# Handover from a recurrence to routed experts: reordered last step, a first routing written apart, names in blocks of 64

### Which function is being tuned?

```python
for t in range(S):
    cur = einsum('bhd,bhe->bhde', u[None] * kt, vt)
    y[:, :, t] = einsum('bhd,bhde->bhe', rt, state + cur)
    state = wt[..., None] * state + einsum('bhd,bhe->bhde', kt, vt)
logits = x @ w_gate                      # 3072 x 8
for idx in argsort(-logits.flatten()):   # token, expert
    if assigned[tok] < 0 and counts[e] < cap:
        assigned[tok] = e; counts[e] += 1
out[mask] = maximum(x[mask] @ w1[e], 0) @ w2[e]      # for each expert, F = 1024
h = out @ w_in                                       # F = 2048
result = (h * clip(h + 3, 0, 6) / 6) @ w_out
```

### What does the change do?

In the last step of the recurrence the scores come ahead of the pick, the last y has a PSUM bank of its own, and the extremes of the earlier logits are taken after the last mask. The first routing has code of its own: unequal parts of the compare, pairs and singles counted apart, the subtraction between them, and the two `names` products on GpSimd. In every routing the limit of a token's expert is taken once, in place of a test over all places, and names are made of 64 columns in 6 blocks in place of 128 columns in 3. In the first gather each tile has a semaphore, and TensorE transposes tile by tile. `w_out` is allocated earlier.

```diff
-        ktT_ps, y_ps, dS_ps, x_ps = ps[:, 2], ps[:, 3], bank(4, D), bank(5, PICK)
+        ktT_ps, dS_ps, x_ps = ps[:, 2], bank(4, D), bank(5, PICK)
+        y_of = [ps[:, 3]] * (STEPS - 1) + [ps[:, 4]]
...
             def choose_first():
                 choose_copied(slice(0, STEPS - 3))
+
+            def ends_before():
                 before = logits[:, 0:STEPS - 3, :].rearrange("p t e -> p (t e)")
...
+                    if n == STEPS - 1:
+                        ends_before()
...
-                if old and (now or not prev):
+                final = bool(now) and now[0] == STEPS - 1
+                if old and (now or not prev) and not final:
                     pick(old[0], old[1], now)
...
+                if final:
+                    pick(old[0], old[1], now)
                 if prev:
                     n, b, c = prev
+                    y_ps = y_of[n]
                     pe.wait_ge(state_ready, n + 1)
-                    wait(pe, xT_ready, n)
+                    if n < STEPS - 1:
+                        wait(pe, xT_ready, n)
+                    else:
+                        pe.wait_ge(total_ready, STEPS - B)
+                        pe.wait_ge(row_copied, STEPS)
...
+            def name_first():
+                over_block = [128, TILES, BLOCKS]
+                pool.wait_ge(first_block, 1)
+                pool.tensor_tensor(names[:, :, 0, :], at_block[:, :, :], tile_no[:, :].unsqueeze(2).to_broadcast(over_block),
+                                   ALU.mult).then_inc(first_names, 1)
+                pool.tensor_scalar(names[:, :, 1, :], at_block[:, :, :], part_no[:, 0:1], None, ALU.mult).then_inc(first_names, 1)
...
-                gather(t)
+                gather(t, first_rows[t])
...
+            def limits(e):
+
+                link(dve.tensor_tensor(open_logits[:, :, :], choice[:, :, :], tile_wide(limit[:, :]), ALU.mult))
+                link(dve.tensor_reduce(own_limit[:, :], open_logits[:, :, :], AX.X, ALU.add))
...
+            def leave(e):
+
                 link(dve.scalar_tensor_tensor(not_run[:, :], not_run[:, :], pick[:, 0:1], not_run[:, :], ALU.not_equal, ALU.mult))
...
                 link(dve.tensor_tensor(flat(place), flat(upto), W, ALU.add))
-                link(dve.tensor_tensor(flat(got), flat(place), ect(limit[:, :]), ALU.is_lt))
-                link(dve.tensor_tensor(flat(got), flat(got), flat(cand), ALU.mult))
-                link(dve.tensor_tensor(flat(place), flat(place), flat(got), ALU.mult))
+                link(dve.tensor_tensor(flat(place), flat(place), flat(cand), ALU.mult))
                 link(dve.tensor_reduce(slot_add[:, :], place[:, :, :, :].rearrange("p e c t -> p t (e c)"), AX.X, ALU.add))
-                link(dve.tensor_tensor(slot[:, :], slot[:, :], slot_add[:, :], ALU.add))
+                link(dve.tensor_tensor(held[:, :], slot_add[:, :], own_limit[:, :], ALU.is_lt))
+                link(dve.tensor_tensor(held[:, :], held[:, :], slot_add[:, :], ALU.mult))
+                link(dve.tensor_tensor(slot[:, :], slot[:, :], held[:, :], ALU.add))
...
-                link(dve.tensor_scalar(slot_q[:, :], slot_i[:, :], 127, None, ALU.bitwise_and))
-                link(dve.tensor_scalar(slot_t[:, :], slot_i[:, :], 7, None, ALU.logical_shift_right))
+                link(dve.tensor_scalar(slot_q[:, :], slot_i[:, :], Q - 1, None, ALU.bitwise_and))
                 link(dve.tensor_copy(q_f[:, :], slot_q[:, :]))
-                link(dve.tensor_copy(t_f[:, :], slot_t[:, :]))
...
+                link(dve.scalar_tensor_tensor(block_f[:, :], slot[:, :], pick_base[:, 0:1], q_f[:, :], ALU.subtract, ALU.subtract))
...
-                shape = [128, TILES // 2, 128]
-                dve.tensor_tensor(at_q[:, tiles, :], to_127[:, :].unsqueeze(1).to_broadcast(shape),
+                shape = [128, TILES // 2, Q]
+                dve.tensor_tensor(at_q[:, tiles, :], to_Q[:, :].unsqueeze(1).to_broadcast(shape),
                                   q_f[:, tiles].unsqueeze(2).to_broadcast(shape), ALU.is_equal).then_inc(names_ready, 1)
...
+            def first_full(r):
+                dve.wait_ge(pairs_counted, r + 1)
+                link(dve.tensor_tensor(rest[:, :], need[J:2 * J, :], counts[r][J:2 * J, E:2 * E], ALU.subtract))
+                dve.wait_ge(counted, r + 1)
+                link(dve.tensor_tensor(full_of[:, :], counts[r][0:J, 0:E], rest[:, :], ALU.is_ge))
+                dve.tensor_reduce(full[0:J, :], full_of[:, :], AX.X, ALU.max).then_inc(full_ready, 1)
...
             for r in range(ROUNDS):
-                find_full(-1, r)
+                first_cuts(r)
+                first_full(r)
+                if r < 2:
+                    own_limits(-1, r == 1)
                 narrow(-1, r)
...
             name_q(-1, 0)
             name_q(-1, 1)
+            leave(-1)
             split(-1, 0)
             take_ids(-1)
...
                     if g == CHOOSE_AT + 2:
                         cut(e + 1, 0)
+                        limits(e + 1)
...
-                    last = pe.matmul(ids_ps, at_q[:, t, :], names[:, t, :, :].rearrange("p c t -> p (c t)"),
-                                     start=(t == 0), stop=(t == TILES - 1))
+                    for side in range(SIDES):
+                        last = pe.matmul(ids_ps[side * Q:side * Q + Q, :], at_q[:, t, :], names[:, t, :, side * ET:side * ET + ET],
+                                         start=(t == 0), stop=(t == TILES - 1), skip_group_check=True)
...
+            def count_first(r):
+                pe.wait_ge(above_ready, 2 * r + 1)
+                for t in range(PAIRED.start, PAIRED.stop, 2):
...
+                last.then_inc(pairs_counted, 1)
+                for t in range(SINGLE.start, TILES):
...
-            transpose_x(-1)
+            for t in range(ET):
+                pe.wait_ge(first_rows[t], 16)
+                for k in range(KC):
+                    last = pe.transpose(feat[k][:, t * PT:(t + 1) * PT], rows[:, t, k * 128:(k + 1) * 128], ident[:, :])
+                    if t == ET - 1:
+                        last.then_inc(xT_ready, 1)
```

More of the change, by code:

```diff
@@ L34 @@
 CAP = N // E
+H1, H2 = F1 // 128, F2 // 128
 PICK = 2 * D + E
@@ L63, in __init__ @@
         self.raw = ctx.enter_context(nc.sbuf_tensor("raw", [128, 2, PART], F32))
+        self.w_out = [ctx.enter_context(nc.sbuf_tensor("w_out" + n, [128, H2, DM], F32R)) for n in ("_hi", "_lo")]
         self.w_in = [ctx.enter_context(nc.sbuf_tensor("w_in" + n, [128, KC * F2], F32R)) for n in ("_hi", "_lo")]
@@ L344, in copy_xT @@
                 act.wait_ge(y_ready, n + 1)
-                act.activation(xT[:, b % 2], y_ps, ACT.Copy).then_inc(xT_ready, 1)
+                act.activation(xT[:, b % 2], y_of[n], ACT.Copy).then_inc(xT_ready, 1)
             def step(stage):
@@ L480 @@
 J = 64
+Q = 64
+SIDES = PT // Q
+BLOCKS = CAP // Q
 ROUNDS = 5
@@ L483 @@
 BASE = 4096
-H1, H2 = F1 // 128, F2 // 128
 MIDS = H1 + H2
@@ L497 @@
 EARLY = len(SPLIT_AT)
+PAIRED, SINGLE = slice(0, 16), slice(16, TILES)
+LINKS = 58
 class Tables:
@@ L508, in __init__ @@
         self.fill, self.limit = sb("fill", [128, E]), sb("limit", [128, E])
-        self.to_127, self.tile_no = sb("to_127", [128, 128], BF16), sb("tile_no", [128, TILES])
-        self.part_no, self.third_no = sb("part_no", [128, 1]), sb("third_no", [128, ET])
+        self.to_Q, self.tile_no = sb("to_Q", [128, Q], BF16), sb("tile_no", [128, TILES])
+        self.part_no, self.block_at = sb("part_no", [128, 1]), sb("block_at", [128, BLOCKS])
         self.open_logits, self.choice = sb("open_logits", [128, TILES, E]), sb("choice", [128, TILES, E], BF16)
@@ L532, in set @@
         pool.iota(self.limit[:, :], [[CAP, E]], base=BASE + CAP, channel_multiplier=0, **iota)
-        pool.iota(self.to_127[:, :], [[1, 128]], base=0, channel_multiplier=0, **iota)
+        pool.iota(self.to_Q[:, :], [[1, Q]], base=0, channel_multiplier=0, **iota)
         pool.iota(self.tile_no[:, :], [[1, CHUNKS], [CHUNKS, B]], base=0, channel_multiplier=0, **iota)
-        pool.iota(self.third_no[:, :], [[1, ET]], base=0, channel_multiplier=0, **iota)
+        pool.iota(self.block_at[:, :], [[Q, SIDES], [PT, ET]], base=0, channel_multiplier=0, **iota)
         pool.iota(self.part_no[:, :], [[0, 1]], base=0, channel_multiplier=1, **iota)
@@ L579, in experts @@
         w_in = [x[:, :].rearrange("p (k f) -> p k f", k=KC) for x in weights.w_in]
-        w_out = pair("w_out", [128, H2, DM])
+        w_out = weights.w_out
         w1, w2 = pair("w1", [128, KC, F1]), pair("w2", [128, H1, DM])
@@ L593, in experts @@
         rank, one_to_J, not_run, fill, limit = tables.rank, tables.one_to_J, tables.not_run, tables.fill, tables.limit
-        to_127, tile_no, part_no, from_p, ones = tables.to_127, tables.tile_no, tables.part_no, tables.from_p, tables.ones
+        to_Q, tile_no, part_no, from_p, ones = tables.to_Q, tables.tile_no, tables.part_no, tables.from_p, tables.ones
```

(123 more changed lines are left out.)

### What does the profiler show before the change?

One profiled execution on the slowest core, in us unless ns is written; L12 is line 12 of the kernel. 1 busy time (PEld: TensorE's weight loads), 2 busy tenths in 40 slices (PEclk: granted clock), 3 DMA queues, 4 the chain that ended last, 5 costly groups with the idle time before them and its releaser, 6 DMA issues.

```text
span 844.7 us, 17496 instructions
## 1 busy us (share of the span) xinstructions
PE 791.2 (94%) x6242; PEld 754.6 (89%) x6242; DVE 590.7 (70%) x1125; ACT 354.2 (42%) x783; POOL 290.9 (34%) x305
## 2 busy tenths in 40 slices
PE   5999999239999999999999999999999999999996
PEld 4999987128899999999999999999999999999996
DVE  7999998787688658756866676677667766873211
ACT  4888886014434333423352334234423432343332
POOL 4344442002455313611351245035403531362133
PEclk9999999559999999999999999999999999999998
DMA  8566661024223101300230032012201210131000
GB/s 303 204 239 229 232 236 62 19 79 154 71 76 103 53 0 50 121 35 0 74 102 28 0 107 88 9 50 72 83 0 50 88 67 0 50 102 54 1 1 29
DMA packets 22407, 70.15 MB, mean 83 GB/s; under 512 B 2912, under 2 KB 9312, under 8 KB 22368
## 3 DMA queue, kind: packets, MB, share of 16 engines
q1 hardware_dynamic: 19296, 60.18, 20.5%
q0 software_dynamic: 3072, 9.44, 3.4%
HBM read 60.17 MB, written 9.44 MB: 82 GB/s over the span
## 4 chain that ended last, share of the span: by engine, by line
PE 73%; DVE 6%; issue 1%; POOL 1%; DMA 0%; ACT 0%; POOLq 0%; DVEq 0%; ACTq 0%
PE ps L1082 24%; PE ps L1086 23%; PE ps L1083 23%; PE ps L1043 1%; DVE at_q L844 1%; PE ps L1074 1%; DVE at_q L933 1%; PE ps L1065 0%; DMA rows<-x_rows,gather_ids 0%; DVE got L902 0%; POOL out L744 0%; POOL act_lo L730 0%; POOL w_out_lo L708 0%; DVE slot_add L905 0%; DVE cuts L841 0%
## 5 line engine op out<-in xcount | busy, mean ns | idle before, releaser
L730 POOL TENSOR_TENSOR act_lo<-gate,act_hi 128x384 fp32r<-128x384 f32 x128 | 152.7, 1193 | 348.4 <-ACT act_hi L799 348.1
L794 ACT ACTIVATE gate<-ps,three 128x384 f32<-128x384 f32 x128 | 74.5, 582 | 229.3 <-PE ps L1086 184.6
L1000 DVE SCALAR_TENSOR_TENSOR gate<-gate,ps 128x384 f32<-128x384 f32 x128 | 70.5, 552 | 95.8 <-ACT gate L794 93.1
L1082 PE MATMUL ps<-yT_hi,w_in_hi 128*128 128x384 f32 x384 | 133.4, 347 | 0.8 <-DVE gate L1000 0.8
L1082 PE MATMUL ps<-w_out_hi,act_hi 128*128 128x384 f32 x384 | 129.8, 338 | 0.0
L1083 PE MATMUL ps<-yT_hi,w_in_lo 128*128 128x384 f32 x384 | 129.4, 337 | 0.0
L1083 PE MATMUL ps<-w_out_lo,act_hi 128*128 128x384 f32 x384 | 128.5, 335 | 0.0
L1086 PE MATMUL ps<-yT_lo,w_in_hi 128*128 128x384 f32 x384 | 88.5, 338 | 0.0
L1086 PE MATMUL ps<-w_out_hi,act_lo 128*128 128x384 f32 x384 | 88.2, 337 | 0.1
L780 ACT ACTIVATE act_hi<-ps 128x384 fp32r<-128x384 f32 x64 | 31.5, 492 | 134.1 <-PE ps L1086 133.1
L984 DVE SCALAR_TENSOR_TENSOR act_lo<-ps,act_hi 128x384 fp32r<-128x384 f32 x64 | 35.5, 555 | 72.6 <-ACT act_hi L780 72.6
(11 more groups left out here) (182 smaller groups left out, 1547.6 us busy)
## 6 DMA issues: line engine op xcount, KB each, us to landing
raw<-in_w SPq DMA_DIRECT2D x48, 512.0 KB, 3.3
attn_wrk<-in_wrk SPq DMA_DIRECT2D x24, 770.5 KB, 4.5
attn_v<-in_v SPq DMA_DIRECT2D x24, 192.0 KB, 4.5
x_rows<-attn_x SPq DMA_DIRECT2D x24, 192.0 KB, 1.9
raw<-in_w_in SPq DMA_DIRECT2D x6, 512.0 KB, 5.3
raw<-in_w_out SPq DMA_DIRECT2D x6, 512.0 KB, 3.7
rows<-x_rows,gather_ids POOLq DMA_INDIRECT x24, 3.1
out<-rows,scatter_ids POOLq DMA_INDIRECT x24, 2.6
```

The costliest lines, as they stand in the source:

```text
L730: pool.tensor_tensor(act[1][:, (H1 + g) % 3, :], gate[:, g % 2, :], act[0][:, (H1 + g) % 3, :].bitcast(F32), ALU.subtract).then_inc(g_lo, 1)
L794: act_.activation(gate[:, g % 2, :], mid[g % 2], ACT.Relu, bias=three[:, 0:1]).then_inc(gate_relu, 1)
L1000: dve.scalar_tensor_tensor(gate[:, g % 2, :], gate[:, g % 2, :], 6.0, mid[g % 2], ALU.min, ALU.mult).then_inc(gate_ready, 1)
L1082: pe.matmul(out_, weights_hi, data_hi, start=start, stop=False)
```

### How fast was the old version?

| what | value |
|---|---|
| time, median of 3 runs | 847.43 us (847.37 to 847.79) |
| the profiled execution's own time | 846.4 us |
| its span | 844.7 us |
| TensorE matmul busy | 791.2 us (94%) |
| VectorE busy | 590.7 us (70%) |
| GpSimd busy | 290.9 us (34%) |
| last scores begin | 139.74 us |
| first compare of the first routing (L844) begins | 153.04 us |
| first row ids (L938) begin | 186.37 us |
| first expert's first matmul (L1082) begins | 195.51 us |

### Did it help?

The edit hardly moved the run time (+0.39%).

The changed kernel took 850.93 us (median of 6 runs, 849.62 to 851.98) against 847.61 us for the kernel before (6 runs): a ratio of 1.0039, with an interval of 1.0024 to 1.0054. It is slower by 3.3 us. The profiled execution took 849.62 us, its span is 847.9 us, against 844.7 us before.

What follows compares the result with a forecast made beforehand. TensorE (94% busy) was taken to bound most of the span, but at the handover to wait for a serial VectorE chain. 847.4 - 4.9 - 0.4 + 2.1 was given as 844.3 us, between 842.2 and 846.7.

Steps and rivals of the forecast that it cites:

- a shorter handover: From the recurrence to the first expert, TensorE mostly waits for a serial VectorE chain; this stretch ends about 4.9 us earlier.
- a wait that would go: One group of names products had waited 0.47 us for the table; 0.4 us credited.
- more names products: Seven later routings each send 48 products of 64 columns instead of 24; 0.3 us each taken, 2.1 us given back.
- falling into slack: Two more VectorE links an expert, 0.7 us, were to cost nothing.
- The end of the recurrence: State product's 0.79 us wait and 1.11 us pick step aside, three reductions leave the mask's way: about 1.2 us earlier.
- the transposes tile by tile: Most of 1.20 us of nine transposes falls before the last gather lands; ScalarE's copies still pace, so 0.4 us.
- The five rounds: First routing: one subtraction per round moves under the count, 0.15 us five times, less 0.2 for limits: 0.5 us.
- From the expert found to the row ids: First routing: shorter passes 0.55 us, names on GpSimd with a shift and cast gone 0.7, halved 0/1 table 1.6.
- The way in which it was said to end on the other side: 27 ns floor costs 4.5 us, lower TensorE clock in first expert's first passes about 2: 849.2 us; no separate chance.

### Why was the prediction wrong?

The prediction was 844.3 us, between 842.2 and 846.7 (its own sum gives 844.2); the kernel took 850.93. It expected 4.9 us from a shorter handover and 0.4 from a wait that would go, 2.1 us back for more names products, and nothing else.

**The main cause: the wait at the end of every expert.** The change takes the limit of each token's expert with two VectorE instructions (0.35 us each) inside seven of the eight experts. The prediction put them at nothing, as falling into slack. That is the step that failed: they stand ahead of a weight split and the last gate, where 0.77 us of slack was left, and move that gate by 1.20 us. TensorE loses 0.54 us in each of seven experts, 3.8 us. With these two instructions one step earlier, where VectorE had been waiting, the kernel took 848.07 us and its ratio to the kernel before fell from 1.0039 to 0.9994, by the same 3.8 us. This alone undoes the loss of the change. The prediction gave no reading of the slack. VectorE is 70% busy over the span, but the slack that counts is that between the last activations (`act_hi`) and TensorE's arrival at them, and the timeline before (ready at 760.32, reached at 761.09 us) would have shown that it is 0.77 us.

**The second cause was not in the prediction at all.** The prediction gave the new places of the buffers no price. By the order and sizes of the buffers, the halved table of column numbers moved all behind it by 128 bytes. One matmul of 384 columns followed another after 175.45 ns in place of 174.54 ns in the last expert, where no instruction changed. An unused buffer of 128 bytes brought 174.08 ns and 847.02 us, and its ratio was 1.0007 against 1.0039: 2.7 us. The other move, `w_out` allocated earlier, worked the other way: put alone into the kernel before, it brought 174.01 ns and a ratio of 0.9985 (0.9970 to 1.0000), so the two partly cancel against the kernel before. With the 128 bytes put back and the limits earlier the kernel took 843.53 us, a ratio of 0.9954 (0.9936 to 0.9973). That this lies so near the predicted 844.3 is in part luck: the handover gave 1.45 us less than forecast and the first expert's waits gave 1.2 more. The Trainium skill, page "SBUF — State Buffer", section "Who interferes with whom", says that TensorE never waits on anyone for SBUF. No wait is seen in the trace either, but the passes depend on where their operands lie, so the rule does not cover this; what in the memory makes the difference no run here shows.

**The names products were sized about right.** The prediction took 0.3 us for each of seven routings, between nothing and 0.65 us. It was 0.36 us, 2.5 in all: products with 64 columns that alternate between the two halves of the output follow each other after 16.3 ns on the mean, those with 128 columns after 25.9 ns. The Trainium skill, page "TensorE: Matmul & The Clock Gate", section "Back-to-back issue gap", gives a floor of about 25 ns for so few columns; the 25.9 ns agree, the 16.3 ns are below it. An estimate by that floor would be 24 x 25 ns, 0.6 us an expert.

**The handover gained 3.45 us and not 4.9.** The end of the recurrence gave 1.7 us, where 1.2 were expected, and the transposes tile by tile 0.64, where 0.4 were. The five rounds, expected to give 0.5 us, cost 0.8: the eight tiles counted singly, with products of 64 columns in the same half of the output, took 0.59 us, 53 ns from one to the next once under way, while the six products of 128 columns there before took 0.33, 27 ns apart. From the expert found to the row ids 1.9 us were won and not 2.85: GpSimd needs 2.4 us for the two products that it took over, longer than the halved table (2.06 us), and the 48 names products, which at the lower clock of this stretch take 1.45 us, came into the path, since VectorE's split in front of the ids was done before them.

**The credit of 0.4 us for a wait was right, and too small.** In the first expert of the kernel before, TensorE waited 0.47 us for the names table, and also 0.79 us for a gate that stood behind the test over all places. Both waits are gone, and the two steps are 0.6 and 0.95 us shorter. This is why the first expert, which bears about the same losses as the others (some 1.2 us), is 0.39 us shorter than before.

**The way in which it was said to end on the other side** did not come: it wanted 27 ns as a floor for each names product and TensorE at its lower clock for the first passes of the expert, and gave 849.2 us. The products went at 16.3 ns, and in the changed kernel the clock is granted in full from 187.5 us on (1.00, 2.4 GHz), while the first expert begins at 191.65. That its time lies nearer to the measured one is luck.

The whole: -3.45 for the handover, -0.39 for the first expert, 6 x 1.19 and 0.39 for the others, -0.40 for the earlier start of this execution; that is 3.3 us, and the spans differ by 3.2.

### What carries over to other kernels?

Before an instruction is put into the queue of an engine that works beside the bounding one, find the item behind it in that queue for which the bounding engine waits first, and read its slack at that very place; an average of 70% busy told nothing here, and moving the item by one step can decide: here it was worth 0.54 us an expert for instructions of 0.70 us. Count what a change costs in the repeated part against what it wins in the part that runs once: 1.19 us six times outweighed 3.45. And when a buffer changes its size, compare the rate of matmuls that nobody touched, since the buffers allocated behind it move too.

### What did the hardware show that was not expected?

The mean pass of the last expert, with the same instructions in it, took four values: 174.54 ns (kernel before), 174.01 (w_out early), 174.63 (the 128 bytes less, w_out late) and 175.45 (128 bytes less, w_out early). The kernels that differ from one of these only in the limits taken one step earlier repeat its value within 0.1 ns (175.40, 174.56 and, with the 128 bytes back, 174.03 against 174.08). Which pairs of addresses are slow, and why, stays open.

Products with 64 columns of weights and few moving columns took 16.3 ns each at 2.4 GHz (granted clock 1.00) when they alternated between two halves of the output partitions. At 1.2 GHz (granted clock 0.50 from 149.8 to 183 us) the alternating ones took (1.45 - 0.172) / 47 = 27 ns, because two start within 4 ns of each other and the next two 53 ns later; those that stay in one half also start 53 ns apart, one at a time. At that clock a product with 128 columns took 27 ns. So a single product of 64 columns cost as much time there as a pair that alternates.

In the profiled execution of the kernel before with w_out early the clock fell back soon after the first expert had begun (at 196.82 us), after TensorE had waited 2.91 us for the gathered rows. Busy time, granted clock (PEclk) and DMA by stretch.

```profile
190.00:197.00 7.00, 4.08 (x25) 3.53 (x24) 5.95 (x12) 1.87 (x4) 3.35 (x4) 0.98 0.65 213
197.00:200.50 3.50, 3.50 (x12) 3.42 (x12) 2.52 (x5) 2.00 (x5) 0.00 (x0) 0.51 0.41 142
200.50:205.00 4.50, 4.50 (x37) 4.34 (x36) 2.64 (x6) 1.33 (x2) 0.00 (x0) 1.00 0.62 198
```

TensorE ran from 197.1 to 200.5 us at 1.2 GHz and did 12 matmuls there; in the kernel before, the same stretch has 25 at a granted clock of 1.00. Its first expert took 85.45 us, 1.4 more than in the kernel before. So the danger of a first expert at the lower clock is real, but it struck an execution of another kernel.

The ninth score matmul of the recurrence's fourth step begins between 27.68 and 29.64 us in the eight profiled executions, in instructions that all share. A comparison of single executions needs a common mark: 31 executions of the kernel before lie between 845.55 and 849.78 us.
